# Attention, top-1 experts and a gated layer on one core: output sums ahead of phase sums, and work moved around the stage boundary

### What does this kernel compute?

```python
# 1. attention: a complex decay per channel, q,k,v,a_re,a_im are (4, 8, 768, 48)
mag = np.sqrt(a_re * a_re + a_im * a_im)
scale = np.minimum(mag, 0.999) / (mag + 1e-06)
a_re_n, a_im_n = (a_re * scale, a_im * scale)
for t in range(S):
    new_re = ar * S_re - ai * S_im
    new_im = ar * S_im + ai * S_re
    S_re, S_im = (new_re + np.einsum('bhd,bhe->bhde', k[:, :, t], v[:, :, t]), new_im)
    y[:, :, t] = np.einsum('bhd,bhde->bhe', q[:, :, t], S_re)
# 2. experts: N = 3072 tokens, D = 384, E = 8, F = 1024, cap = N // E
logits = x @ w_gate          # pairs in falling order fill experts up to cap
for e in range(E):
    out[assigned == e] = np.maximum(x[mask] @ w1[e], 0.0) @ w2[e]
# 3. gated layer, d_ff = 1536
return ((x @ w_a) * (x @ w_b)) @ w_out
```

### What was edited?

In the even rounds the sum of outputs goes ahead of the phase sum on TensorE, the copy of the logits goes to the front on ScalarE, and the angle goes behind the state step on VectorE. The routing constants are built in GpSimd's lead-in and no longer at its end; in the lead-in GpSimd waits for a ratio before its last products. At the start of the experts VectorE makes one step size first and the others later, and increments seven of its eight groups of semaphores inside the search. TensorE gets three more filler products before the first x tile, and two, two and one behind the three tiles.

```diff
-WARM_UP = 13
+WARM_UP = 16
+BETWEEN_TILES = (2, 2, 1)
...
                     for hf in range(2):
                         decay_qk(0, 0, hf)
+                    constants_of_route(pool, step, t)
                     for hf in range(2):
                         rotate_first(hf)
                     for hf in range(2):
                         decay_to_end(0, 0, hf)
                     queries_and_keys(1, 1, 0)
+                    pool.wait_ge(s["ratio_made"], after("ratio_made", 2))
                     keys_to_end(1, 1)
...
                 pipeline(pool, start, body)
-                constants_of_route(pool, step, t)
+                pool.wait_ge(s["wo_low"], after("wo_low", G // 2 - 1, 1))
...
                     if mid:
                         copy_turned(mid[0], 0)
+                    if late and u == 0:
+                        copy_logits(back_one(act, late[0]))
                     if u == 0:
                         cosines(m1)
                         arctan(m2)
                         to_exp()
                     if pre:
                         decays(*pre)
-                    if late:
+                    if late and u != 0:
                         copy_logits(back_one(act, late[0]))
...
                         gram32(mid[0], 0)
+                    if late and u == 0:
+                        sum_y(*late)
                     if m2 is not None:
                         sum_phase(m2, u, pre)
-                    if late:
+                    if late and u != 0:
                         sum_y(*late)
...
                     square_sum(3)
+                    left_side(2, 0)
                     invert(2)
                     ratio(2, 0)
-                    left_side(2, 0)
...
                     if mid:
                         scale(*mid, 0)
+                    if late and late[1] == 0:
+                        first_step(*late)
                     if u == 0:
                         angle(m2)
-                    if late and late[1] == 0:
-                        first_step(*late)
                     if late:
                         second_step(*late)
...
-            credit(dve, "asked", "expert_found", "idx_ready", "x_low", "h_low", "x2_low", "ab_made", "ab_low")
+            credit(dve, "asked")
...
-            for i in range(NSEARCH):
-                ins = nc.vector.tensor_scalar(steps[:, i:i + 1], limit, 2.0 / NTH ** (i + 1), None, ALU.mult)
-            ins.then_inc(bound_made, 1)
+            step_of = lambda i: nc.vector.tensor_scalar(steps[:, i:i + 1], limit, 2.0 / NTH ** (i + 1), None, ALU.mult)
+            step_of(0).then_inc(bound_made, 1)
             dve.wait_ge(bound_made, 2)
             thresholds(nc.vector, 0).then_inc(bound_made, 1)
             dve.wait_ge(bound_made, 3)
             next(first_start)
-            for _ in route_vector(dve, 0, alone=True):
+            for i in range(1, NSEARCH):
+                ins = step_of(i)
+            ins.then_inc(bound_made, 1)
+            dve.wait_ge(bound_made, 4)
+            first_search = route_vector(dve, 0, alone=True)
+            credits = (("expert_found", "idx_ready", "x_low", "h_low"), ("x2_low", "ab_made", "ab_low"))
+            for names in credits:
+                for _ in range(4):
+                    next(first_search)
+                credit(dve, *names)
+            for _ in first_search:
                 pass
...
-            for _ in range(WARM_UP):
-                nc.tensor.matmul(tb[3][:, 0:HD], wo[0][:, 0, 0:P], wo[0][:, 0, :], start=True, stop=True)
-            turn_x(pe, 0)
+            def keep_running(products):
+                for _ in range(products):
+                    nc.tensor.matmul(tb[3][:, 0:HD], wo[0][:, 0, 0:P], wo[0][:, 0, :], start=True, stop=True)
+
+            keep_running(WARM_UP)
+            for i, products in enumerate(BETWEEN_TILES):
+                turn_x(pe, 0, (i,))
+                keep_running(products)
```

More of the change, by code:

```diff
@@ L1564, in experts, with turn_x @@
     x_banks = [tb[0], tb[1], ps_r]
-    def turn_x(pe, p):
-        for i in range(TT):
+    def turn_x(pe, p, tiles=range(TT)):
+        for i in tiles:
             pe.wait_ge(x_gathered[i], after_moves("x_gathered", p))
```

### Where does the old version spend its time?

One profiled execution on the slowest core, in us unless ns is written; L12 is line 12 of the kernel. 1 busy time (PEld: TensorE's weight loads), 2 busy tenths in 40 slices (PEclk: granted clock), 3 DMA queues, 4 the chain that ended last, 5 costly groups with the idle time before them and its releaser, 6 DMA issues.

```text
span 1149.0 us, 36535 instructions
## 1 busy us (share of the span) xinstructions
PE 1064.8 (93%) x14125; PEld 978.2 (85%) x14125; DVE 819.2 (71%) x1792; ACT 517.0 (45%) x963; POOL 442.0 (38%) x468
## 2 busy tenths in 40 slices
PE   1899999999999934999999999999999999999997
PEld 1577777877877823999999999999999999999997
DVE  5789999999999867874774874874874874874221
ACT  6667777777777541313323323323323323323322
POOL 6556555555566433812502502502502502502401
PEclk8889999999999965999999999999999999999999
DMA  6233344444433453121021021030020030030000
GB/s 131 57 77 80 80 89 89 89 89 89 89 81 77 89 173 126 33 88 46 13 103 35 14 105 32 14 108 29 14 110 27 14 115 22 14 116 21 15 7 21
DMA packets 171922, 75.20 MB, mean 65 GB/s; under 512 B 148336, under 2 KB 166512, under 8 KB 171888
## 3 DMA queue, kind: packets, MB, share of 16 engines
q1 hardware_dynamic: 168816, 65.30, 21.8%
q0 software_dynamic: 3072, 9.44, 2.5%
HBM read 65.29 MB, written 9.44 MB: 65 GB/s over the span
## 4 chain that ended last, share of the span: by engine, by line
PE 58%; DVE 4%; DMA 1%; issue 1%; ACT 0%; POOL 0%; SPq 0%; DVEq 0%; POOLq 0%; ACTq 0%
PE tb L1942 26%; PE acc L1588 7%; PE acc L1590 7%; PE acc L1589 7%; PE tb L1588 2%; PE tb L1589 2%; PE tb L1590 2%; DVE slot L1302 1%; PE ps_r L1501 1%; DMA w1s<-in_moe_w 1%; PE tb L1571 0%; DVE thr L1294 0%; PE tb L1895 0%; PE tb L1896 0%; PE tb L1899 0%
## 5 line engine op out<-in xcount | busy, mean ns | idle before, releaser
L1768 ACT CAST ab_high<-ab 128x384 fp32r<-128x384 f32 x96 | 49.3, 513 | 224.2 <-DVE ab L1851 208.3
L1851 DVE TENSOR_TENSOR ab<-tb,a_sb 128x384 f32<-128x384 f32 x96 | 53.3, 556 | 99.0 <-PE tb L1942 93.6
L1636 POOL TENSOR_TENSOR w_low<-w1s,w_high 128x384 fp32r<-128x384 f32 x64 | 65.7, 1036 | 144.1 <-ACT w_high L1713 144.1
L1561 POOL DMA_INDIRECT xg<-x_rows,tok_next x24 | 25.8, 1074 | 220.0 <-issue 190.1
L1942 PE MATMUL tb<-x_high,wb_high 128*128 128x384 f32 x288 | 99.6, 346 | 0.0
L1942 PE MATMUL tb<-x_high,wa_high 128*128 128x384 f32 x288 | 97.4, 338 | 0.0
L1588 PE MATMUL acc<-wo_high,ab_high 128*128 128x384 f32 x288 | 97.0, 337 | 0.4 <-DVE ab_low L1854 0.4
L1942 PE MATMUL tb<-x_high,wa_low 128*128 128x384 f32 x288 | 96.9, 337 | 0.0
L1854 DVE TENSOR_TENSOR ab_low<-ab,ab_high 128x384 fp32r<-128x384 f32 x96 | 54.1, 563 | 60.1 <-ACT ab_high L1768 60.1
L1590 PE MATMUL acc<-wo_high,ab_low 128*128 128x384 f32 x288 | 96.5, 335 | 0.0
L1589 PE MATMUL acc<-wo_low,ab_high 128*128 128x384 f32 x288 | 96.5, 335 | 0.0
(11 more groups left out here) (314 smaller groups left out, 3032.1 us busy)
## 6 DMA issues: line engine op xcount, KB each, us to landing
w1s<-in_moe_w SPq DMA_DIRECT2D x8, 1536.0 KB
w2s<-in_moe_w SPq DMA_DIRECT2D x8, 1152.0 KB, 9.5
a_re_in<-in_a_re SPq DMA_DIRECT2D x32, 192.0 KB, 3.1
a_im_in<-in_a_im SPq DMA_DIRECT2D x32, 192.0 KB, 3.6
qk<-in_q SPq DMA_DIRECT2D x26, 192.0 KB, 2.7
qk<-in_k SPq DMA_DIRECT2D x26, 192.0 KB, 3.4
vv<-in_v SPq DMA_DIRECT2D x48, 96.0 KB, 2.9
x_rows<-ysb SPq DMA_DIRECT2D x24, 192.0 KB, 3.0
```

The lines of the kernel that those rows point to most:

```text
L1636: nc.gpsimd.tensor_tensor(w1p[1][:, f % NW1, :, :], w1_tile(f), w1p[0][:, f % NW1, :, :].bitcast(F32), ALU.subtract).then_inc(s["w1_low"], 1)
L1851: nc.vector.tensor_tensor(ab[:, f % 2, :], tb[(2 * f + 1) % 4][:, 0:CAP], a_sb[:, f % 2, :], ALU.mult).then_inc(s["ab_made"], 1)
```

### How fast was the old version?

| what | value |
|---|---|
| median of 3 runs | 1150.36 us (1148.25 to 1150.58) |
| the profiled execution | 1150.92 us, span 1149.0 us |
| busy share of PE, DVE, ACT, POOL | 93%, 71%, 45%, 38% |
| mean granted TensorE clock | 0.97 |
| chain that ended last, by engine | PE 58%, DVE 4%, DMA 1%, issue 1% |
| stores of x, from issue to landing (median) | 3.0 us |

### Did it help?

The edit saved 0.71% of the run time.

The change took the kernel from 1150.45 us (1148.25 to 1150.58) to 1141.99 us (1140.41 to 1142.71), 4 runs each; the ratio is 0.9929, 95% interval 0.9912 to 0.9946. The profiled execution after has a span of 1139.8 us against 1149.0 us, 9.2 us less.

The account below looks back on a forecast made before the run. The prediction took VectorE and TensorE to alternate as the limit in attention. Its terms, 6 + 0.5 + 0.3 + 0.8 + 0.5, about 8 us, gave 1142.4 us, between 1138.5 and 1148.0 us.

Parts of the forecast that it names:

- TensorE's hole of 0.66 us before the phase sums: Even rounds of attention: the output sum fills TensorE's wait for the end decays, 0.55 us a pass, about 6 us over eleven.
- its claim that the sum needs only the first state step: Even rounds: the output sum can start where TensorE stopped, since the state step ends some 0.9 us sooner.
- The eleventh pass: Attention loop: eleven passes were counted at 0.55 us each, about 6 us together.
- 0.5 us for the lead-in: End of the lead-in: GpSimd no longer overlaps the ratio, perhaps 0.5 us gained.
- The boundary: Between attention and experts: taking GpSimd's constants away moves the start of the experts only some 0.3 us.
- the last store of x: End of attention: issued about 406.4 us and landing 3.0 us later, it limits the gain there to some 0.3 us.
- VectorE's start: Start of experts: VectorE begins 0.8 us behind ScalarE, mostly its increments; these and step sizes moved give about 0.9 less 0.1 us.
- the step sizes: Start of experts: four of five move into waits; together with the increments, about 0.9 us less 0.1 us given back.
- The fillers' 0.5 us: First expert: filler products hold TensorE's clock through the x tiles and first products, counted as 0.5 us.
- the reason given for what hides them: First expert: the second layer waits for a GpSimd split ending at 459.25 us, hiding most of the 1.5 us lost.
- The loss before: First expert: slow third x tile and nine products at half rate were taken to lose 1.5 us.
- The way to the slower side: Attention loop: angle under GpSimd's products takes 1.6 us, phase sum comes late, each pass grows 0.3 us; 1152.5 us, slower 0.06.

### Why was the prediction right, and where it was not?

- **The main cause is the order of the even rounds, and it was foreseen with its size.** Forecast: TensorE's hole of 0.66 us before the phase sums is filled by the output sum, 0.55 us a pass, 6 us in all. Measured: ten even rounds took 308.52 us in place of 314.47 us, 5.95 us less, 0.6 us each, and TensorE's wait for the end decays (an exponential on ScalarE), 6.5 us in total, was gone. With this reorder alone the kernel took 1145.38 us, and its ten rounds 308.82 us.
- **TensorE's new order carries only with both moves beside it.** TensorE's output sum waits for whatever ends last of three: the products before it, the first state step on VectorE, and ScalarE's copy of the logits out of the bank that it overwrites. With the angle put back ahead of the state step the kernel took 1147.81 us and TensorE waited 5.2 us for the state; with the copy of the logits put back behind the exponentials it took 1150.14 us, no faster than the kernel before, and TensorE waited 7.1 us for that copy. The prediction named the angle; its claim that the sum needs only the first state step left the copy out. The two moves beside TensorE's old order were not run.
- **The eleventh pass was counted too much, and the lead-in too little; the two about cancel.** The first even round does not follow the others, since TensorE is at half rate (1.2 GHz) there in part: the granted clock was 0.50 from 58 to 62 us. Forecast were 0.55 us for this pass and 0.5 us for the lead-in, the work ahead of the loop. VectorE entered the loop 3.10 us earlier. 1.26 us of that stood before the operations that GpSimd stretched, since TensorE was already at full rate (a phase product took 0.88 us at 32.96 us; before, 1.62 us at 32.93 us). 1.84 us came from GpSimd's wait: three VectorE operations took 1.42, 0.95 and 0.94 us in place of 1.63, 1.76 and 1.75 us. Then the round gave 1.75 us back: the output sum, now first, ran at half rate (1.95 and 1.91 us where the same work takes 1.14 and 1.10 us) and put the phase sum on VectorE's path, which waited 2.46 us. 1.35 us was left.
- **How much of that 1.35 us is the change and how much the clock stays open.** TensorE did the same work up to 32.9 us in both kernels, within 0.05 us, and yet came to its full rate at that point in one profile and more than 4 us later in the other. Two kernels that differ from the kernel after only inside the even rounds (the angle put back, the copy put back) have the same lead-in, and in their profiles that product took 1.62 us as well: VectorE began its second scaling at 44.50 and 44.51 us there, at 43.47 us in the kernel after and at 44.73 us in the kernel before. So about 1.0 us of the 1.26 us is the clock, and some 0.2 us the change. By the Trainium skill, page "TensorE: Matmul & The Clock Gate", Part 1, section "What's actually happening", the number of slow products at the start varies from run to run of one kernel. These traces agree. At the first mask the scatter is as large as the gain: 71.74 us in the kernel after and 73.09 us before, but 71.34 us in the kernel before with the routing constants alone moved, 75.14 us with the reorder alone, 70.02 and 72.94 us in the two kernels with the lead-in of after. The profiled pair (9.2 us) also flatters the change a little against the medians (8.46 us), since the profiled execution before was slower than all four runs of its kernel, and the one after faster than its median.
- **The boundary was mis-sized: 0.3 us forecast, 1.24 us measured.** Taking GpSimd's routing constants away from there looked worth over 1 us, and was. The step that failed was the claim that the last store of x, issued about 406.4 us, would then hold the boundary with a landing of 3.0 us. With the routing constants alone moved, the gap behind the last copy of the logits fell from 1.58 to 0.33 us, and SyncE went on 2.52 us after that store's issue. A median of landing times is no bound for one store, and here a term of 1 us hung on it.
- **VectorE's start was right, the step sizes were not.** Seven groups of semaphore increments fewer bring VectorE 0.64 us nearer to ScalarE (0.14 us behind it in place of 0.78 us), as forecast. The four step sizes moved into a wait should have given about 0.2 us net more, but from VectorE's first operation to the first expert's w1 it is 32.02 us against 31.98 us. TensorE's transpose of the maximum came 0.39 us later relative to VectorE, and VectorE waits 0.32 us for it. The earlier start probably ran into TensorE's own start of the stage; no run isolates that.
- **The fillers' 0.5 us is not shown, and the reason given for what hides them was not the one.** Filler products between the first x tiles were to keep TensorE's clock up. They do: the granted clock is 1.00 where it is 0.50 without them. But with and without them the rest of the kernel from the first expert's w1 on takes 706.16 and 706.17 us, while other profiles with the fillers took 705.12 to 705.95 us there; the medians differ by 0.75 us, within the noise. Locally the gain shrinks: the third hidden tile was ready 20.15 us after that load with them and 21.49 us without, the first product tile of the gated layer 48.08 and 48.36 us, and in the kernel before, also without them, 48.05 us. The prediction held that the second layer waits for GpSimd's split of the second weights, which ended at 459.25 us; but in the kernel before TensorE came to that layer only at 460.17 us, without a gap. In the kernel after it waits in that layer 1.5 us in two pieces for the low part of the hidden tiles from VectorE (0.6 us in the kernel before, and not at all in the kernel after with the fillers taken away). The loss before was also less than 1.5 us: from the third tile to the products of the next search it was 3.79 us before and 2.70 us after.
- **The way to the slower side did not come about.** The angle took 0.95 us in its new place, not 1.6 us. The forecast of the slower side was that it would run under GpSimd's products and lengthen each pass by 0.3 us. In the profile with the reorder alone the operation behind it took the overlap with GpSimd (1.44 us for what takes 0.61 us in the kernel after), and yet its ten rounds, 308.82 us, lie within the 308.52 to 309.03 us of the three profiles whose loop is that of the kernel after. The time given for this way, 1152.5 us, is also more than its own terms make: 1150.4 + 11 x 0.3 - 2.1 = 1151.6 us.
- **That the sum came out close is in part cancelling.** In the profiled pair attention gave 7.49 us for 6.5 us forecast (1.35 us of it up to the first mask, no more than the scatter there), the boundary with VectorE's start 1.88 us for 1.1 us, and what came behind lost 0.17 us where 0.5 us was to be won. The forecast was about 8 us, the medians say 8.46 us.

That VectorE and GpSimd stretch each other is in the rows: with GpSimd's wait for the ratio taken away, VectorE's three operations took 1.74, 1.77 and 1.76 us in place of 1.42, 0.95 and 0.94 us, and GpSimd's two products 3.42 us in place of 1.97 us. By the Trainium skill, page "SBUF — State Buffer", section "SBUF: two separate sides", the two engines take turns at one pair of ports, held for a whole instruction, when VectorE has two SBUF inputs. The rows agree with that.

### What carries over to other kernels?

Look for the engine that stands still just before a long unbroken run of its own that another engine waits for, and ask which piece of its later work could already start: here 0.66 us in a round was worth 0.6 us. Move at once everything that this piece waits for, also a copy of 0.19 us that frees its bank, since one late condition brings the whole hole back. A gain in a lead-in, a faster clock or an earlier start counts only up to the next engine that is not ready; measure it between marks on both sides of that engine. And compare such a stretch over several profiles: here one and the same code took 705.12 to 706.16 us, so a single pair cannot show half a microsecond.

### What did the runs show of the hardware that was not expected?

- The rate that TensorE has in the first rounds differs between profiles. The output sum of the first even round, started between 59.7 and 65.8 us, took 1.95 us in the profiles of after, of the reorder alone, of the late copy, without the fillers and without GpSimd's wait, and 1.14 us in those of before, of the angle ahead and of the early constants. All five profiles of the first kind have the output sum first together with the earlier state step, none of the second kind has both, so part of this may be the order and not chance. The first mask fell between 70.02 and 75.14 us.
- In the lead-in the granted clock and the products' lengths do not agree: in the kernel after it reads 1.00 from 26 to 30 us, while the phase product at 28.38 us took 1.65 us, for which 0.91 us is usual. There the lengths are what tells the rate.
- With nothing behind its last work, the boundary of a stage cost 0.33 to 0.34 us from ScalarE's last operation to its next, and the seven groups of increments on VectorE's side about 0.09 us each, an estimate (0.64 us by 7).
